# Expert rows gathered three tiles ahead, probability products in front of the first tile's x, and the second tile's registers read there

### What does this kernel compute?

```python
logits = np.einsum('bsd,de->bse', x, w_gate)          # 8 experts
local_gate = 1.0 / (1.0 + np.exp(-np.einsum('bsd,de->bse', x, w_local).squeeze(-1)))
for b in range(B):                                    # 4 x 576 rows
    prev_e = -1
    for s in range(S):
        fresh_e = int(np.argmax(logits[b, s]))
        if s == 0 or local_gate[b, s] < 0.5: e = fresh_e
        else: e = prev_e if prev_e >= 0 else fresh_e
        prev_e = e
        ls = logits[b, s] - logits[b, s].max()
        p = np.exp(ls); p /= p.sum() + 1e-09
        h = np.maximum(x[b, s] @ w1[e], 0.0)          # 512 -> 1024
        out[b, s] = p[e] * (h @ w2[e])                # 1024 -> 512
```

### Which lines change?

The gathers run three tiles ahead instead of two, with the same two buffers, and the first three are issued before the wait for the tables. GpSimd waits at the end for the gathers of both buffers. On TensorE the 20 probability products come before `turn_x(0, 0)`, with 4 identity transposes after them and 8 after the turn; 18 instead of 20 transposes come ahead, and the 2 in the first tile are gone. The registers of the second tile are read in front of the probability products, after a wait on a new semaphore; the wait for the tables moves to the fourth tile.

```diff
@@ gpsimd
         pool.wait_ge(gather_ready, 1)
-        gather(0)
-        gather(1)
+        for t in range(3):
+            gather(t)
         pool.wait_ge(tables, 1)
 
         def scatter(t):
-            if t + 2 < TILES + 1:
-                gather(t + 2)
+            if t + 3 < TILES + 1:
+                gather(t + 3)
...
-        pool.wait_ge(gathered[0], pool.value_load(last_tile[0:1, 1:2], min_val=16, max_val=16 * TILES))
+        landed = pool.value_load(last_tile[0:1, 1:2], min_val=16, max_val=16 * TILES)
+        pool.wait_ge(gathered[0], landed)
+        pool.wait_ge(gathered[1], landed)
@@ tensor
         rows_left_banks(pe)
-        keep_busy(p_down[:, 1], 20)
+        keep_busy(p_down[:, 1], 18)
+        pe.wait_ge(registers_made, 2)
+        second_weights = [None]
...
-        turn_x(0, 0)
+        second_weights[0] = weights_of(1)
         pe.wait_ge(prob_ready, 1)
         for n in range(N):
             last = nc.tensor.matmul(p_down[:, 0, 0:P], low_hot[:, n], moved_prob[:, 2 * n * TPAD:2 * n * TPAD + P], start=(n == 0), stop=(n == N - 1))
         last.then_inc(table_ready, 1)
+        keep_busy(p_down[:, 1], 4)
+        turn_x(0, 0)
+        keep_busy(p_down[:, 1], 8)
...
         def tile(t, j):
-            if t == 1:
-                pe.wait_ge(tables, 1)
-            elif j:
+            if j and t > 1:
                 last_weights[0] = weights_of(t - 1)
-            weights = weights_of(t) if t else (0, 0)
+            weights = weights_of(t) if t > 1 else second_weights[0] if t else (0, 0)
...
             turn_hidden(t)
-            if t == 0:
-                keep_busy(p_down[:, 1], 2)
             if t == 3:
+                pe.wait_ge(tables, 1)
                 end_of[0] = pe.value_load(last_tile[0:1, 0:1], min_val=LEAST, max_val=TILES - 1)
@@ vector
-        v.tensor_copy(expert_of[:], expert_row)
-        v.tensor_copy(weights_at[:], p_small[0:1, 96:96 + TILES])
+        v.tensor_copy(expert_of[:], expert_row).then_inc(registers_made, 1)
+        v.tensor_copy(weights_at[:], p_small[0:1, 96:96 + TILES]).then_inc(registers_made, 1)
```

More of the change, by code:

```diff
@@ L1167, in experts @@
     tables = sem("tables")
+    registers_made = sem("registers_made")
     weight_loaded = [sem(f"weight_loaded{n}") for n in range(IN_FLIGHT)]
```

### Where does the old version spend its time?

One profiled execution on the slowest core, in us unless ns is written; L12 is line 12 of the kernel. 1 busy time (PEld: TensorE's weight loads), 2 busy tenths in 40 slices (PEclk: granted clock), 3 DMA queues, 4 the chain that ended last, 5 costly groups with the idle time before them and its releaser, 6 DMA issues.

```text
span 1112.7 us, 20088 instructions
## 1 busy us (share of the span) xinstructions
PE 1056.5 (95%) x7134; PEld 921.6 (83%) x7135; DVE 514.0 (46%) x1022; ACT 470.5 (42%) x914; POOL 367.8 (33%) x340
## 2 busy tenths in 40 slices
PE   6999899999889999988999998999989999999996
PEld 5766789999678999967899996999877778877785
DVE  4665544545444454544444452222365534245641
ACT  5775534444454344445334343122214433334531
POOL 5455222633503263350336324279210112111111
PEclk9999999999999999999999999999989999999999
DMA  7887051614434361543235113341055533154511
GB/s 164 195 186 178 31 139 41 174 51 128 136 85 92 95 168 49 129 132 88 53 103 137 57 39 119 113 136 56 20 202 174 188 114 119 52 188 167 198 40 40
DMA packets 110650, 127.28 MB, mean 114 GB/s; under 512 B 67213, under 2 KB 67213, under 8 KB 110544
## 3 DMA queue, kind: packets, MB, share of 16 engines
q1 hardware_dynamic: 104480, 114.54, 36.0%
q0 software_dynamic: 3520, 10.75, 3.1%
q10 hardware_dynamic: 2544, 0.59, 0.2%
HBM read 87.90 MB, written 10.22 MB: 88 GB/s over the span
## 4 chain that ended last, share of the span: by engine, by line
PE 83%; DMA 4%; ACT 4%; DVE 3%; issue 3%; SPq 2%; POOL 1%; POOLq 0%; ACTq 0%; DVEq 0%
PE mlp_banks L697 18%; PE mlp_banks L689 18%; PE p_down L1382 11%; PE p_up L1382 8%; PE aux L647 7%; PE score_banks L623 6%; PE score_banks L630 5%; DMA xg<-mlp_rows,gather_at 3%; PE aux L590 1%; PE p_turn L1409 1%; PE p_x L1376 1%; DMA mlp_rows<-z_rows 1%; DVE stat L939 1%; PE mlp_banks L672 1%; PE mlp_banks L623 1%
## 5 line engine op out<-in xcount | busy, mean ns | idle before, releaser
L794 ACT ACTIVATE ex<-score_banks,stat 128x576 f32<-128x576 f32 x132 | 97.8, 741 | 178.0 <-DVE stat L939 178.0
L469 POOL CAST w_hi<-stage 128x1024 fp32r<-128x1024 f32 x64 | 66.7, 1042 | 288.0 <-PE mlp_banks L689 240.3
L689 PE MATMUL mlp_banks<-u_hi,w_hi 128*128 128x320 f32 (+1 forms) x512 | 157.0, 307 | 3.7 <-ACT u_hi L843 3.3
L697 PE MATMUL mlp_banks<-hid_hi,w_hi 128*128 128x320 f32 (+1 forms) x512 | 158.5, 310 | 0.9 <-DVE hid_lo L987 0.8
L948 DVE SCALAR_TENSOR_TENSOR ex<-score_banks,stat,ex 128x576 f32<-128x576 f32 x132 | 107.7, 816 | 106.8 <-ACT stat L798 105.7
L474 POOL TENSOR_TENSOR w_lo<-stage,w_hi 128x1024 fp32r<-128x1024 f32 (+1 forms) x70 | 154.2, 2204 | 4.8
L689 PE MATMUL mlp_banks<-u_hi,w_lo 128*128 128x320 f32 (+1 forms) x512 | 151.3, 296 | 0.0
L697 PE MATMUL mlp_banks<-hid_hi,w_lo 128*128 128x320 f32 (+1 forms) x512 | 151.3, 296 | 0.0
L697 PE MATMUL mlp_banks<-hid_lo,w_hi 128*128 128x320 f32 (+1 forms) x512 | 151.3, 296 | 0.0
L689 PE MATMUL mlp_banks<-u_lo,w_hi 128*128 128x320 f32 (+1 forms) x512 | 151.3, 295 | 0.0
L987 DVE SCALAR_TENSOR_TENSOR hid_lo<-mlp_banks,hid_hi 128x256 fp32r<-128x256 f32 (+1 forms) x128 | 58.4, 456 | 113.4 <-ACT hid_hi L845 112.8
(11 more groups left out here) (238 smaller groups left out, 1888.2 us busy)
## 6 DMA issues: line engine op xcount, KB each, us to landing
stage<-in_moe_w_ch SPq DMA_DIRECT2D x64, 512.0 KB, 3.7
w_raw<-in_moe_w SPq DMA_DIRECT2D x64, 512.0 KB, 5.1
q_tiles<-q_parts SPq DMA_DIRECT2D x30, 320.0 KB, 3.8
q_tiles<-q_parts SPq DMA_DIRECT2D x60, 160.0 KB, 4.1
k_tiles<-k_parts SPq DMA_DIRECT2D x60, 144.0 KB, 3.4
raw_q<-in_q SPq DMA_DIRECT2D x32, 128.0 KB, 3.3
raw_v<-in_v SPq DMA_DIRECT2D x32, 128.0 KB, 2.9
raw_k<-in_k SPq DMA_DIRECT2D x28, 128.0 KB, 2.7
```

The lines of the kernel that those rows point to most:

```text
L469: nc.gpsimd.tensor_copy(w_hi[:, n % RING], stage[:, n % 2]).then_inc(w_upper, 1)
L689: last = nc.tensor.matmul(bank[:, 0:w], ch1(a, g, d, c), of[:, d, cols], start=(d == 0 and n == 0), stop=(d == KC - 1 and n == 2))
L697: last = nc.tensor.matmul(bank[:, 0:w], ch2(a, g, q, c), of[:, q, 0:w], start=(q == 0 and n == 0), stop=(q == QUARTER - 1 and n == 2))
L794: nc.scalar.activation(ex_of(n), score_of(n), ACT.Exp, bias=stat[:, n % 4, 0:1], scale=-1.0).then_inc(exp_done, 1)
```

### What were the times without the change?

| what | before |
|---|---|
| median of 3 runs | 1113.15 us (1111.93 to 1114.92) |
| profiled execution | 1114.45 us, its span 1112.7 us |
| PE busy | 1056.5 us, 95% of the span |
| 850 us to the end: PEld `p_x` waits for the gather DMA | 11.1 us in total, 18 times |
| the same: PE matmuls `p_x` wait for it | 4.2 us in total, 5 times |
| 20 identity transposes ahead of the first x | start 818.92 us, 2.37 us |
| first gather issued, its instruction | 821.07 us, 1.27 us |
| `moved_prob`, operand of the probability products | start 821.05 us, 1.29 us |
| first tile's `x_upper`, `x_lower` | start 825.89 us, 0.60; 826.52 us, 0.69 |
| first products of the first tile (x16) | start 829.81 us, 5.66 us |
| ScalarE casts the next expert's first 4 pieces | start 832.72 us, 3.91 us |

### What happened to the run time?

Run time went down by 0.57%.

The changed kernel takes 1107.49 us (median of 7 runs, 1105.8 to 1109.8) where the kernel before takes 1113.15 us (7 runs). The ratio is 0.9943, 95% interval 0.9933 to 0.9953: 5.7 us faster by the medians. The profiled execution took 1106.8 us with a span of 1105.1 us; that is 7.6 us less than the span before, because the profiled execution of before was 1.3 us over its median and this one 0.7 us under.

A forecast was written before the change was run, and what follows sets the result against it. TensorE was taken to bound the hand-over and the expert tiles. 7.0 us from the tiles plus 3.2 from the hand-over gave 10.2, perhaps a few tenths taken back: 1103.3 us, range 1101.0 to 1107.0.

The forecast's parts named there:

- The forecast of 7.0 us for this part: Expert tiles: rows gathered a tile earlier end TensorE's waits, 6.5 us plus about 0.6 in the last tile.
- the sum's second term: Hand-over from routing to tiles: products run before x, first tile gains about 2.5 us, 0.58 us issue wait goes: 3.2 us.
- ScalarE's weight casts: First tile: ScalarE still casts the next expert's weights after the tables, so the tile gains only about 2.5 us.
- The strongest way to slower: Hand-over: clock falls, x some 2 us later; gathers delay scatters 0.3 us a tile: about 1118 us; chance of slower 0.02.

The follow-up runs named there:

- the hand-over alone: The changed kernel with its gathers two tiles ahead again, so only the new order from routing to the expert tiles remains: 1113.64 us, ratio 1.0001.

### Why the direction was right and the size was not

The forecast was 1103.3 us with a range of 1101.0 to 1107.0, that is 9.9 us gained; measured were 1107.49 us and 5.7 us gained, outside the range by 0.5 us.

**The main cause of the gain is the gathers three tiles ahead.** With them alone the kernel took 1107.11 us against 1113.22 (ratio 0.9949, 0.9937 to 0.9961), 6.1 us, all that the whole change brings. Eighteen tiles take 225.8 us in every kernel with the deeper gathers and 230.3 to 232.1 us in the others: in the kernel before, the wait for the rows held TensorE's matmuls up for as much as 1.26 us in a tile (its weight loads for 1.70, where the prediction had 1.4), and the rows now have a whole tile of 12.5 us more. Both buffers stay and the gather is issued at the same moment; only its use moves. The forecast of 7.0 us for this part (6.5 in the tiles, 0.6 in the last) was read from one trace that lies at the high end: 6.3 plus 0.7 in the pair of traces, but in the two other kernels with gathers two ahead the 18 tiles took only 4.5 and 5.4 us more than 225.8.

**The step that failed is the sum's second term: that 3.2 us gained at the hand-over would reach the end.** The forecast had 7.0 us from the tiles plus 3.2 from the hand-over; 6.1 and nothing were measured. The gain at the hand-over itself is there. The products ran in front of x at full clock (2.45 us for 20, where it had been 4.51) behind a pause of 1.33 us, and ScalarE's weight casts limited the first tile as forecast. But with this part alone the kernel took 1113.64 us against 1113.22 (ratio 1.0001, 0.9985 to 1.0017). Three things go into it:

- The size of the term depends on the trace that it is read from. It was 3.7 us in the pair of traces; but the stretch of 24.24 us in the trace of before took 23.24 and 23.18 us in two other kernels with the same order, against 20.5 to 20.6 us in four kernels with the new one. Against these two the gain is 2.7 us, over all three traces 3.0. This is not the main part of the miss.
- The change puts 8 transposes more, 16 instructions, ahead of the tiles. The prediction counted their time and not their place in the code. After the last branch TensorE runs dry in the final down, always until 4.4 to 4.7 us after the last turn has started; in the kernel before it has done 8 of the 24 products by then, in the changed one 3. The kernel before with 8 idle transposes more, and nothing else, shows the same stop after 3 products, a final section of 9.51 us instead of 8.65, and 1114.52 us (ratio 1.0013, 1.0001 to 1.0025). The place of the code costs 0.9 us.
- The clock falls to half behind some of the pauses. In the trace of the changed kernel it fell behind 1.84 us in the final down: 13 products took 4.84 us instead of 3.28, 1.6 us lost. In that of the hand-over alone it fell behind the two pauses of the first tile, 1.78 and 0.98 us, for 1.3 us.

2.7 less 0.9 less about 1.3 leaves 0.5 us, within the interval of the run with the hand-over alone, which is about 1.8 us to either side. That the clock takes most of the rest is supported by its runs: the four fastest of ten, 1108.58 to 1112.36 us, are the four with the highest mean granted clock. How often the clock falls in either place can't be said from one trace for each kernel, so this split of the loss is an estimate and not shown.

The counter-test of the place of the code: 14 idle transposes at the very start of the changed kernel, 28 instructions, let the final down run in one piece (7.95 us for the section instead of 11.31), and the kernel took 1103.79 us, ratio 0.9918 (0.9905 to 0.9932). The mean granted clock was 0.996 or 0.997 in all five runs of this kernel and 0.991 to 0.995 in the seven of the change. A second kernel without the stop, where the 14 transposes stand in the first tile instead, took 1102.19 us, ratio 0.9907 (0.9892 to 0.9922). So where the final down does not stop, 9.2 us are gained, 3.1 more than with the gathers alone. Of these, 0.7 us come from removing the stop that the kernel before has too (7.95 us for the section instead of 8.65), and about 2.4, most of the gain at the hand-over, reach the end. That 1103.79 us is near the forecast of 1103.3 is therefore in part luck. Taking 8 transposes away instead put the stop back to 8 products but brought no time that can be told from noise (1106.59 us, ratio 0.9946, 0.9932 to 0.996): in its trace the final section was 2.6 us shorter, but 0.8 us went at the hand-over, where the clock fell, and 3.5 us in stages ahead of the edited code, behind two falls of the clock (0.73 from 505 to 510 us, 0.50 from 692 to 698).

Each of the eight kernels traced had a packet of 16 KB on an instruction queue 1.5 to 2.5 us after the last turn's start, those without a stop too; this is the DMA view of the changed kernel from 1088 to 1089 us, just ahead of its pause:

```profile
q8 instruction: 1, 0.02, 7.8%
```

The strongest way to slower, the clock falling in the pause ahead of the products and scatters held up by the deeper gathers, did not come: the granted clock was 1.00 there in the trace of the change, and the tiles kept their 12.5 us. It was not far off: with 8 transposes fewer the pause was 1.54 us instead of 1.33, and the clock fell right behind the products.

### What carries over to other kernels?

A transfer that is late by a fraction of a stage, round after round, is cured by asking for it one stage earlier, and no new buffer is needed where the old one is already free at that point: read when its buffer was freed against when it was issued. A change in the number of instructions can move a stall in code far behind it: look where the engine runs dry in the code that follows a taken branch, and try a few idle instructions in a place where the engine waits anyway. A gain of 3 us read from one pair of traces should be checked against the spread of that stretch in other runs of the same order, here 1 us. And a trace that is slower than expected should be compared stage by stage from its start: here 3.5 us were lost more than a hundred microseconds ahead of the edit.

### What did the runs show of the hardware?

- The place of code sets a stall: the final down stopped after 8, after 3 or after none of its products by 16 or 28 instructions far ahead of it, and went on 4.4 to 4.7 us after the last turn's start in all six kernels that stopped.
- The granted clock after a pause is not settled by the pause alone. After 1.84 us of it in the final down the clock fell in the changed kernel; after 1.86 us at the same place it stayed at full in the kernel before with 8 transposes more (13 products in 4.84 and in 3.28 us). The Trainium skill, page "TensorE: Matmul & The Clock Gate", section "Part 1: The HAM clock gate", states that the gate follows how busy the engine has been and that its effect varies from run to run; these two numbers, of two kernels with one trace each, fit that.
- The same order of work at the hand-over took 24.24, 23.24 and 23.18 us in three traces: the clock was at half for a longer or a shorter part of it, and the 20 probability products took 4.51, 3.89 and 4.24 us.
- In both kernels whose final down did not stop, one of the instruction queues carried 63 packets of 16 KB; in the six others it carried 64.
